# Splitting w_out and half of w_in by accumulating transfers, and another VectorE order in the ramp

**Profiler page.** One profiled execution on the slowest core, in us unless ns is written; L12 is line 12 of the kernel. 1 busy time (PEld: TensorE's weight loads), 2 busy tenths in 40 slices (PEclk: granted clock), 3 DMA queues, 4 the chain that ended last, 5 costly groups with the idle time before them and its releaser, 6 DMA issues.

```text
span 498.1 us, 9369 instructions
## 1 busy us (share of the span) xinstructions
PE 482.8 (97%) x3799; PEld 433.8 (87%) x3799; DVE 274.0 (55%) x485; ACT 249.1 (50%) x654; POOL 87.9 (18%) x147
## 2 busy tenths in 40 slices
PE   7799799999999999999999999999999999999997
PEld 5598698888887888888899989989998999989997
DVE  3789974895739855695369554833063503450130
ACT  3878753884548653784078384154113521261212
POOL 2673123222124213132021110000000100010000
PEclk9999999999999999999999999999999999999999
DMA  8960163013400321012200600001000110002002
GB/s 323 391 197 2 43 206 114 0 43 106 149 3 0 107 70 61 0 43 79 112 3 1 204 0 1 1 0 72 25 0 3 47 49 1 1 0 96 1 0 97
DMA packets 13439, 33.03 MB, mean 66 GB/s; under 512 B 1362, under 2 KB 1362, under 8 KB 13396
## 3 DMA queue, kind: packets, MB, share of 16 engines
q1 hardware_dynamic: 13396, 32.43, 18.6%
HBM read 27.71 MB, written 4.72 MB: 65 GB/s over the span
## 4 chain that ended last, share of the span: by engine, by line
PE 83%; DVE 9%; ACT 4%; issue 2%; DMA 1%; POOL 1%; POOLq 0%; DVEq 0%; ACTq 0%
PE dense L441 43%; PE pt_ps L441 9%; PE score L441 9%; PE pt_ps L670 6%; PE score L670 6%; PE dense L518 4%; PE pt_ps L493 3%; PE score L476 2%; DVE tmp L991 2%; DVE wr L961 1%; DVE negmax L924 1%; ACT vp L723 1%; DVE prob_t L952 1%; DMA qk<-qk_steps 1%; POOL ident L1319 1%
## 5 line engine op out<-in xcount | busy, mean ns | idle before, releaser
L441 PE MATMUL dense<-xr,wr 128*128 128x512 f32 (+2 forms) x480 | 102.0, 372 | 0.8 <-ACT tmp L765 0.8
L441 PEld LDWEIGHTS dense<-xr,wr 128*128 128x128 f32 x480 | 87.7, 188 | 13.8 <-ACT tmp L765 1.2
L441 PE MATMUL dense<-ar,wr 128*128 128x512 f32 (+2 forms) x456 | 99.5, 374 | 0.0
L441 PEld LDWEIGHTS dense<-ar,wr 128*128 128x128 f32 x456 | 82.3, 188 | 11.2 <-DVE wr L961 0.2
L991 DVE SCALAR_TENSOR_TENSOR tmp<-tmp,taps 128x512 f32<-128x512 f32 (+2 forms) x80 | 57.3, 717 | 22.2 <-ACT tmp L773 20.7
L441 PE MATMUL dense<-wr,xr 128*128 128x512 f32 x216 | 49.7, 390 | 0.0
L723 ACT ACTIVATE vp<-score,bias 128x128 f32<-128x128 f32 x128 | 45.0, 382 | 8.6 <-DVE bias L928 8.3
L1247 POOL TENSOR_TENSOR vp<-vp,recip 128x1024 f32<-128x1024 f32 x16 | 31.0, 1937 | 97.7 <-DVE recip L937 97.7
L441 PEld LDWEIGHTS dense<-wr,xr 128*128 128x128 f32 x216 | 40.4, 188 | 8.2
L765 ACT ACTIVATE tmp<-dense 128x512 f32<-128x512 f32 (+2 forms) x40 | 22.0, 550 | 32.3 <-PE dense L441 32.3
L1319 POOL TENSOR_TENSOR ident<-ident,minus_half 128x1 f32<-128x1 f32 x18 | 9.9, 550 | 151.6 <-DVE ident L1114 151.6
(11 more groups left out here) (114 smaller groups left out, 705.2 us busy)
## 6 DMA issues: line engine op xcount, KB each, us to landing
vp<-v_rows SPq DMA_DIRECT2D x32, 256.0 KB, 3.9
qk<-qk_steps SPq DMA_DIRECT2D x10, 768.0 KB, 4.4
out_t<-vp SPq DMA_DIRECT2D x16, 288.0 KB, 2.2
x2keep<-w_in SPq DMA_DIRECT2D x2, 1024.0 KB, 11.2
qk<-w_in SPq DMA_DIRECT2D x1, 2048.0 KB, 8.8
qk<-qk_steps SPq DMA_DIRECT2D x3, 512.0 KB, 4.9
x2keep<-w_out SPq DMA_DIRECT2D x1, 1280.0 KB, 14.4
vp<-w_spatial_t SPq DMA_DIRECT2D x1, 1152.0 KB
```

What stands on the lines that cost most here:

```text
L441: last = mm(dst, stationary(a, t), moving(c, t), start=(t == 0 and n == 0), stop=(t == of - 1 and n == 2))
```

**Starting point.**

| | us |
|---|---|
| time, median of 3 (lowest to highest) | 500.98 (500.77 to 501.01) |
| the profiled execution, its own time / its span | 499.9 / 498.1 |
| PE busy | 482.8 (97%) |
| DVE, ACT, POOL busy | 274.0 (55%), 249.1 (50%), 87.9 (18%) |
| first matmul of `up(0)` | 27.20 |
| first matmul of `down_piece` | 49.59 |

**Computes.**

```python
# 1: attention with a window of 64 positions
scores = scale * q @ k^T;  scores = where(0 <= i - j < 64, scores, -1e9)
x = softmax(scores) @ v                      # heads side by side: [4, 576, 512]
# 2: first feed-forward layer
h = relu(x @ w_in)                           # w_in [512, 1024]
conv_out = sum(conv_w[k] * h shifted by k-1 positions, k = 0..2)
x = (h * sigmoid(conv_out)) @ w_out          # w_out [1024, 512]
# 3: second layer, with its own weights
h = relu(x @ w_in2);  u, v = halves of h;  v_n = layer norm of v
out = (u * (w_spatial @ v_n + b)) @ w_out2
```

**Modification.** The raw copies of w_out and of the first half of w_in disappear. GpSimd starts a transfer from memory straight to the fp32r tensor `[0]`, which rounds on the way. Then GpSimd (w_in) or VectorE (w_out) writes the negative of that into `[1]`, and a second transfer from memory, with `accum_op=ALU.add`, adds the raw weights to it, which leaves the low part. The other half of w_in is split as before. Two small scalings become `tensor_tensor` with a constant column, `softmax_maximum(3)` and `reciprocals(3)` move behind a `copy_transposed`, and the dummy products of `keep_running` are 8 instead of 7 at the start, and none instead of 4 ahead of `up(0)`.

```diff
--- before.py
+++ after.py
@@ -128,11 +128,7 @@
         def v_win(g):
             return v_early[:, g, :] if g < V_EARLY else v_ring[:, (g - V_EARLY) % 3, :]
 
-        raw_in = carve(x2keep, 0, KT, F)
-        OUT_A = 5
-        OUT_EARLY = 3
-        raw_out_a = carve(x2keep, WI, OUT_A, D)
-        raw_out_b = carve(x2keep, 0, FT - OUT_A, D)
+        raw_in = carve(x2keep, 0, KT, F // 2)
         x2last = carve(vp, 3 * D, KT, LAST_PART)
         raw_in2 = carve(qk, 0, KT, F)
         raw_sp = carve(vp, 0, ST, S)
@@ -185,17 +184,19 @@
         qk_third = [sem(f"qk_third{i}") for i in range(3)]
         v_loaded = [sem(f"v_loaded{i}") for i in range(3)]
         v_first = [sem(f"v_first{i}") for i in range(2)]
-        in_loaded = [sem(f"in_loaded{i}") for i in range(2)]
-        out_loaded = [sem(f"out_loaded{i}") for i in range(2)]
+        in_loaded = sem("in_loaded")
+        in_hi_loaded = sem("in_hi_loaded")
+        in_lo_added = sem("in_lo_added")
+        in_negated = sem("in_negated")
+        out_hi_loaded = sem("out_hi_loaded")
+        out_lo_added = [sem(f"out_lo_added{i}") for i in range(2)]
         taps_loaded = sem("taps_loaded")
         in2_loaded = sem("in2_loaded")
         sp_loaded = sem("sp_loaded")
         out2_loaded = sem("out2_loaded")
         split_hi_in = sem("split_hi_in")
-        split_hi_out = sem("split_hi_out")
-        early_hi_out = sem("early_hi_out")
+        out_negated = sem("out_negated")
         split_lo_in = sem("split_lo_in")
-        split_lo_out = sem("split_lo_out")
         in2_hi = sem("in2_hi")
         in2_lo = sem("in2_lo")
         late_hi = sem("late_hi")
@@ -310,9 +311,8 @@
         N_PIECES = WI // 512
         SPLIT_V = [*range(KT, 2 * KT), *range(KT)]
 
-        def raw_out(t):
-
-            return raw_out_a[:, t, :] if t < OUT_A else raw_out_b[:, t - OUT_A, :]
+        w_in_t = w_in.rearrange("(t p) n -> p t n", p=P)
+        w_out_t = w_out.rearrange("(t p) n -> p t n", p=P)
 
         def in_piece(t, i):
 
@@ -363,16 +363,15 @@
                 sp.dma_start(qk[:, QK * first:QK * end], qk_steps[b, :, QK * first:QK * end]).then_inc(loaded, 16)
 
 
-            w_in_t = w_in.rearrange("(t p) n -> p t n", p=P)
-            w_out_t = w_out.rearrange("(t p) n -> p t n", p=P)
             load_steps(0, 0, 2, qk_first)
             load_steps(0, 2, 4, qk_second)
             load_steps(0, 4, 6, qk_rest)
             load_steps(0, 6, NB, qk_last)
-            sp.dma_start(raw_in[:, :, 0:F // 2], w_in_t[:, :, 0:F // 2]).then_inc(in_loaded[0], 16)
-            for g in range(V_EARLY):
-                load_v(g)
-            sp.dma_start(raw_in[:, :, F // 2:F], w_in_t[:, :, F // 2:F]).then_inc(in_loaded[1], 16)
+            load_v(0)
+            load_v(1)
+            sp.dma_start(raw_in, w_in_t[:, :, F // 2:F]).then_inc(in_loaded, 16)
+            load_v(2)
+            load_v(3)
             load_v(4)
             sp.dma_start(taps[:, :], conv_w).then_inc(taps_loaded, 16)
             sp.wait_ge(score_done, 2)
@@ -395,11 +394,6 @@
                 if n == 0:
                     load_v(5)
                     load_v(6)
-                    sp.dma_start(raw_out_a, w_out_t[:, 0:OUT_A, :]).then_inc(out_loaded[0], 16)
-                if n == RAMP - 1:
-
-                    sp.wait_ge(split_lo_in, N_PIECES)
-                    sp.dma_start(raw_out_b, w_out_t[:, OUT_A:FT, :]).then_inc(out_loaded[1], 16)
 
             sp.wait_ge(score_done, DOUBLES)
             sp.dma_start(raw_in2, w_in2.rearrange("(t p) n -> p t n", p=P)).then_inc(in2_loaded, 16)
@@ -531,7 +525,7 @@
                     n = FT * c + f
                     if c == 0 and f % KT == 0:
 
-                        pe.wait_ge(split_lo_in, N_PIECES // 2 if f == 0 else N_PIECES)
+                        pe.wait_ge(*((in_lo_added, 16) if f == 0 else (split_lo_in, KT)))
                     if f >= 3:
 
                         pe.wait_ge(relu_done, n - 2)
@@ -552,7 +546,7 @@
                 if d == 0:
                     if c == 0:
 
-                        pe.wait_ge(split_lo_out, t + 1)
+                        pe.wait_ge(out_lo_added[t // KT], 16)
 
                     pe.wait_ge(gated_lo, FT * c + t + 1)
                 if t == 0:
@@ -577,7 +571,7 @@
                        start=True, stop=True)
 
             pe.wait_ge(zeroed, 1)
-            keep_running(7)
+            keep_running(8)
             pe.wait_ge(built, 6)
             scores(0)
             scores(1)
@@ -593,7 +587,6 @@
             transposes(2)
             values(2)
             scores(4)
-            keep_running(4)
             for c in range(NC - 1):
                 up(c)
                 done = 0
@@ -734,15 +727,10 @@
                     last = nc.scalar.activation(xt[0][:, :, dst], x_acc(n)[:, :, src], ACT.Copy)
                 last.then_inc(x_hi, 1)
 
-            def split_in(i):
-
-                act.wait_ge(in_loaded[i // KT], 16)
-                nc.scalar.activation(in_piece(win[0], i), in_piece(raw_in, i), ACT.Copy).then_inc(split_hi_in, 1)
-
-            def split_out(t):
-
-                act.wait_ge(out_loaded[0 if t < OUT_A else 1], 16)
-                nc.scalar.activation(wout[0][:, t, :], raw_out(t), ACT.Copy).then_inc(split_hi_out, 1)
+            def split_in(t):
+
+                act.wait_ge(in_loaded, 16)
+                nc.scalar.activation(win[0][:, t, F // 2:F], raw_in[:, t, :], ACT.Copy).then_inc(split_hi_in, 1)
 
             def gate_high(c, f):
                 W = WIDTH[c]
@@ -784,22 +772,18 @@
 
                             act.wait_ge(x2_filled, KT * c)
                         gate_high(c, f - 2)
-                    if c == 0 and f in (3, 5, 7):
-                        split_out(OUT_EARLY + (f - 3) // 2)
 
             exponentials(0)
             exponentials(1)
             exponentials(2)
             split_in(0)
-            split_in(1)
             x_high(0)
             exponentials(3)
+            split_in(1)
+            x_high(1)
             split_in(2)
-            x_high(1)
+            x_high(2)
             split_in(3)
-            x_high(2)
-            for i in range(4, 8):
-                split_in(i)
             exponentials(4)
 
             act.wait_ge(taps_loaded, 16)
@@ -812,9 +796,6 @@
                         exponentials(n + 2)
                     if n == CYCLES[c][0]:
                         gate_high(c, FT - 1)
-                    if n == RAMP:
-                        for t in range(FT - 2, FT):
-                            split_out(t)
             up(NC - 1)
             gate_high(NC - 1, FT - 1)
 
@@ -925,14 +906,16 @@
                                   in_=score_view(n).rearrange("p h (i n) -> p h i n", i=4), op=ALU.max, axis=AX.X,
                                   negate=True).then_inc(negmax_done, 1)
                 dve.wait_ge(negmax_done, n + 1)
-                vec.tensor_scalar(bias[:, n % RING, :], negmax[:, n % RING, :], SCALE, None, ALU.mult
-                                  ).then_inc(bias_done, 1)
+                if n == 0:
+                    dve.wait_ge(softmax_consts, 2)
+                vec.tensor_tensor(bias[:, n % RING, :], negmax[:, n % RING, :],
+                                  scale_col[:, :].to_broadcast([P, HEADS]), ALU.mult).then_inc(bias_done, 1)
 
             def reciprocals(n):
 
                 dve.wait_ge(exp_done, n + 1)
-                vec.tensor_scalar(denom_e[:, n % RING, :], denom[:, n % RING, :], 1e-9, None, ALU.add
-                                  ).then_inc(denom_done, 1)
+                vec.tensor_tensor(denom_e[:, n % RING, :], denom[:, n % RING, :],
+                                  eps_col[:, :].to_broadcast([P, HEADS]), ALU.add).then_inc(denom_done, 1)
                 dve.wait_ge(denom_done, n + 1)
                 vec.reciprocal(recip[:, n % RING, :], denom_e[:, n % RING, :]).then_inc(recip_done, 1)
 
@@ -952,19 +935,13 @@
                 vec.tensor_copy(prob_t[:, :, :].rearrange("p (c i) n -> p c (i n)", c=2), pt_ps[:, :, :]
                                 ).then_inc(prob_t_done, 1)
 
-            def out_low(t):
-
-                if t < OUT_EARLY:
-                    dve.wait_ge(early_hi_out, t + 1)
-                else:
-                    dve.wait_ge(split_hi_out, t - OUT_EARLY + 1)
-                vec.tensor_tensor(wout[1][:, t, :], raw_out(t), wout[0][:, t, :].bitcast(F32), ALU.subtract
-                                  ).then_inc(split_lo_out, 1)
-
-            def out_high(t):
-
-                dve.wait_ge(out_loaded[0], 16)
-                vec.tensor_scalar(wout[0][:, t, :], raw_out(t), 1.0, None, ALU.mult).then_inc(early_hi_out, 1)
+            def negate_out(half):
+
+                tiles = slice(half * KT, (half + 1) * KT)
+                if half == 0:
+                    dve.wait_ge(out_hi_loaded, 16)
+                vec.tensor_scalar(wout[1][:, tiles, :], wout[0][:, tiles, :].bitcast(F32), -1.0, None, ALU.mult
+                                  ).then_inc(out_negated, 1)
```

(59 more changed lines are left out.)

**Estimate beforehand.** TensorE was taken to bound the kernel after the ramp, almost alone from about 68 us. The terms 2.3 + 1 + 1 - 1 = 3.3 us faster gave 497.7 us, range 494.3 to 503.5.

**Effect.** New time over old: 1.0202, so slower.

The changed kernel took 510.20 us (median; 509.26 to 510.94) against 500.88 us beside it: ratio 1.0202, 95% interval 1.0183 to 1.0221. It is 9.3 us slower, where 3.3 us faster were forecast. Its profiled execution took 509.66 us, with a span of 507.9 us.

What follows compares the result with a forecast made beforehand.

Steps and rivals of the forecast that it cites:

- 1 us at the start of up(0): Ramp: GpSimd's four negatives, about 1 us each, and the start of the transfers may delay the first normalisation, costing 1 us.
- a delay of the ramp reaches the end one for one: After the ramp TensorE bounds the kernel, so what the ramp saves or loses reaches the end in full.
- The way to slower, as forecast,: Ahead of up(0), two transfers and negatives in series: low part at 31 us, 504 us with w_out late; slower: chance 0.25.
- The price of an accumulating transfer: Ahead of up(0): between near 5.0 us, as 768 KB took later, and 11.2 us, as 1024 KB took in the crowded start.
- The gain on w_out: VectorE's taps start about 4 us sooner without splitting w_out; their end and the exponentials come 2 to 2.5 us earlier.
- 1 us for a steadier clock: TensorE behind its 3.49 us wait for exponentials: less idle time and a steadier clock may give 1 us more.
- 1 us for two late low parts: The two low parts at 61.09 us, 2.94 us, also go, worth up to another 1 us.

**Why the prediction was wrong.**

**The main cause.** The changed kernel is 9.3 us slower because GpSimd is an in-order queue and w_in's new split put two things ahead of the softmax normalisations of the ramp: a wait of 11.4 us for the rounding transfer, and 5.9 us of negatives. The first normalisation began at 24.2 us with its input ready at 14.4 us, TensorE idled 8.7 us, and the first product of `up(0)` moved from 27.20 to 36.84 us. With w_in split as before and all the rest changed, the kernel takes 499.24 us against 500.14 us. Behind this limit stands a second, w_in's accumulating transfer: with the normalisations alone put ahead, TensorE waited 11.6 us for it instead, and the kernel took 511.15 us.

**The step that failed** is the term "1 us at the start of up(0)", the price of what GpSimd does ahead of the first normalisation: it measured 9.64 us. The forecast priced the negatives and the start of the transfers there, but not GpSimd's wait for the first transfer, which stands in the same queue ahead of the normalisation. It also took each negative at 1 us; they took 1.47 us each. With the four negatives moved to ScalarE the kernel took 505.67 us, and with the normalisations also moved ahead of the second transfer 501.77 us. The premise that a delay of the ramp reaches the end one for one held: the traces are 9.05 us apart at the start of the eighth double's scores (68.51 and 77.56 us), and the times 9.3 us.

**The way to slower, as forecast,** was half of it. It had the rounding transfer, the negatives and the accumulating transfer in series, and the low part landing at 31 us; it landed at 31.7 us. That agreement is partly luck: the first transfer took 12.3 us and the negatives 5.9 us, against 11 and 4 us, and the second transfer 8.4 us, against 11 us. And it was not what ended last: the normalisations came after the same wait, and `up(0)` found the weights there 5 us ahead of its other operand. With the normalisations first and the negatives left on GpSimd, the transfer became the limit: 11.6 us of waiting, 511.15 us. Of the edits to GpSimd's program only both together, the negatives on ScalarE and the normalisations first, brought the kernel to 501.77 us, and there TensorE still waited 3.28 us for that transfer.

**The price of an accumulating transfer** was bounded in the forecast by loads before the change: 5.0 us for 768 KB, 11.2 us for 1024 KB in the crowded start. In the changed kernel the three accumulating transfers of 1024 KB landed after 8.4, 8.9 and 12.7 us. Two parts are shown. Making it a plain copy cut its landing from 9.7 to 7.8 us and the time from 501.77 to 498.54 us. Holding back 1.3 MB of loads that SyncE issues at that moment cut it from 12.1 to 8.6 us and the time from 511.15 to 505.81 us. The Trainium skill, in "DMA: Bandwidth & Descriptors" (Anatomy of one DMA — SWDGE), fits 2.0 us plus bytes / 436e3 for a transfer that GpSimd issues, an estimate of 4.4 us for 1024 KB; no transfer of w_in here came near it, the plain second one included (7.8 us).

**The gain on w_out** was right in kind and too large in size. The forecast's own terms were 4 us for the earlier start of the taps, less 1.4 to 2 us for each of two negatives, plus 1.2 us for two low parts that leave the loop. They add up to 1.2 to 2.4 us, and not to the 2 to 2.5 us that it used. Measured in the changed kernel, relative to `up(0)`, the taps start 2.5 us sooner (6.29 against 8.82 us) and the negatives take 1.22 us each. VectorE's rounding of w_out had filled time in which it otherwise waits for the transposes, the exponentials and the first tap (1.26, 0.55 and 0.77 us in the changed kernel). From the start of `up(0)` to the attention scores for which TensorE waits it was 1.55 us less.

The forecast added 1 us for a steadier clock and 1 us for two late low parts, both in the stretch behind those scores, 8.24 us long before the change. In the changed kernel it took 9.20 us, 0.96 us more, at the lower clock. With w_in split as before it took 6.89 us, but that was one execution in which the clock stayed at 2.4 GHz; in four other kernels with w_out by transfers and w_in as before it took 7.80 to 8.03 us. So little of these 2 us is shown. In the trace of the 499.24 us kernel the sum at the end of that stretch is 1.95 us; a new wait of 0.64 us at 74 us, whose cause the profile does not name, takes about 0.6 us off, and the spans of the two executions are 1.4 us apart. The medians are 0.9 us apart.

**The small parts** stand in no term of the forecast, and by themselves they are worth nothing: alone they gave 500.79 us against 500.14 us, though `up(0)` began 1.2 us sooner. But the VectorE order is no decoration. With w_out split by transfers and all small parts undone the kernel took 503.33 us instead of 499.24 us: in its trace an addition of 0.17 us, ahead of the copy of the transposes, took 3.92 us beside GpSimd's subtractions.

**Open.** What decides TensorE's clock behind the wait of 2.3 to 3.5 us ahead of the seventh double's scores was not tried. In five of the fourteen traces it stayed at 2.4 GHz (waits of 2.28 to 3.03 us), and the stretch to the next scores took 6.88 to 6.90 us; in nine it fell to 1.2 GHz for a part (waits of 2.28 to 3.49 us), and the stretch took 7.80 to 9.20 us. The length of the wait alone does not tell the two apart.

**To carry to other kernels.**

Before giving an in-order engine a wait for a transfer, list what stands behind it in that engine's program and when each of those is ready; the price here was the delay of the first normalisation, 9.8 us, and not the 5.9 us of work added. When two limits stand in series, removing one can show nothing (511.15 us, with the normalisations put first) where removing both shows most of the loss (501.77 us), so test them together before dropping a theory. Accumulating transfers save engine work but hold the DMA engines longer than plain ones, so they belong where little waits for the data (TensorE waited 0.3 us for w_out's low part in the changed kernel and 0.2 us with w_in split as before), and not in the ramp.

**What the runs showed of the hardware.**

- With an accumulating transfer in flight the DMA engines, busy by their share in the profile, moved 203 to 217 GB/s over four microseconds, against 383 to 391 GB/s with a plain one in the same four. These are the bytes that the profile counts; whether the reading of the old values is among them is not shown.
- A 128x8 operation of VectorE on SBUF, 0.17 us alone, took 2.43, 3.92, 5.49 and 7.09 us beside back-to-back GpSimd operations, and ended when that series ended. The Trainium skill, in "SBUF — State Buffer" (Who interferes with whom), says that a VectorE instruction with two SBUF inputs contends with a GpSimd instruction that reads SBUF, and one in a two-port mode contends with GpSimd too, and that the one that comes second is blocked for the whole instruction of the other. The traces agree that it blocks, in the two-operand form and in the immediate form alike, but here the wait ran over up to five GpSimd instructions in a row.
- Not every such operation is held so long. One took 0.33 us before the change (at 27.91 us) and one 0.94 us with w_in as before (at 28.76 us), each ending within 0.04 us of the end of the first of four subtractions. What lets one in between two instructions and holds another over the series was not tried.
- Four negatives of 128x512 took 5.87 us on GpSimd and 2.19 us on ScalarE; VectorE took 1.22 us for one of 128x2048.
- With seven dummy products at the start (two traces) they ended 0.8 us before the first data, and the 32 score products of the second double took 1.96 us. With eight (twelve traces) the gap was 0.3 to 0.7 us and the products took 1.04 to 1.06 us.
